# Pooled heads taken in pairs, and the pooled values summed on GpSimd

## The diff under test

Three things change. Heads 2i and 2i+1, whose pooled queries and keys lie on rows 0 to 63 and 64 to 127, are taken together in slots 2, 4, 6 and 8: their score matmuls alternate between the halves and write the two banks A0 and A1, their transposes and products with the values stand in the slot after, each head in its own bank, and VectorE and ScalarE take both heads in turn. The tiles of the band move from slots 9, 11, ... to 10, 12, .... Second, GpSimd sums the pooled values of every element; in the passes the half k = 1 is loaded over the normalised rows (prob_or_un, now four tiles wide) as soon as these are transposed, and not into the gated values at the end of the step. Third, GpSimd splits second-weight chunks 0 and 1 in the opening and chunks 2 to 7 behind the value sums of element 1.

```diff
-        SCORES_AT = [S0 + u for u in range(UD)] + [S0 + UD + 2 * i for i in range(NT)]
+        SCORES_AT = [2 + u for u in range(UD)] + [2 + UD + 2 * i for i in range(NT)]
-        POOLING = {2: [("v", 1)], 3: [("qk", 2)], 5: [("qk", 3)]}
+        POOLING = {3: 2, 5: 3}
             if opening(b):
                 return Y[u % 2], Y[2 + u % 2], P[u % 2]
+            if u < UD:
+                return A[u % 2], A[u % 2], A[u % 2]
             return A[0], A[1], A[1]
+        def raw_values(b, k):
+            if k == 0:
+                return x[0:GP, 0:4, :]
+            return (shared if opening(b) else prob_or_un)[0:GP, :].rearrange("p (r c) -> p r c", r=4)
+        def pair_at(b, s, lag):
+            return [u for u in range(0, UD, 2) if b is not None and SCORES_AT[u] + lag == s]
...
             def load_v(b, k):
                 if later(b):
-                    if k == 0:
-                        sp.wait_ge(uT_ps, 6 * b)
-                    else:
-                        sp.wait_ge(step_over, b)
+                    sp.wait_ge(uT_ps if k == 0 else unT_ps, 6 * b)
...
+            def pair_scores(b, u):
+                n = b * NU + u
+                if opening(b) and u >= 2:
+                    pe.wait_ge(shifted, n)
+                elif u >= 2:
+                    pe.wait_ge(normed, UD * b + u)
+                elif later(b):
+                    pe.wait_ge(uT_sb, 6 * b)
+                pe.wait_ge(qk_pooled, b * 4 + u // 2 + 1)
+                for t in range(2):
+                    for h in range(2):
+                        qk = qkd[D * h:D * h + D, u // 2, :]
+                        last = mm(banks(b, u + h)[0][0:GQ, t * G:(t + 1) * G], qk[:, t * GQ:(t + 1) * GQ], qk[:, 2 * GQ:GT], start=True, stop=True)
+                        if t == 1:
+                            last.then_inc(scores, 1)
...
                     for u in unit_at(b, m, s, LAG_AV):
                         unit_av(b, u)
+                    for u in pair_at(b, s, 1):
+                        unit_transpose(b, u)
                     if down:
                         mlp_down(m, s - LAG_DOWN, 0)
                     for u in unit_at(b, m, s, 0):
                         unit_scores(b, u)
+                    for u in pair_at(b, s, 0):
+                        pair_scores(b, u)
+                    for u in pair_at(b, s, 1):
+                        unit_transpose(b, u + 1)
                     if down:
                         mlp_down(m, s - LAG_DOWN, 1)
+                    for u in pair_at(b, s, 1):
+                        unit_av(b, u)
+                        unit_av(b, u + 1)
...
-            def pool_v(b, k):
-                dve.wait_ge(ld_vraw[k], 16 * (b + 1))
-                nc.vector.tensor_reduce(vd[:, k, :, 0:D], vraw[k].rearrange("p r (h c) -> p h c r", h=H), axis=AX.X,
-                                        op=ALU.add).then_inc(v_pooled, 1)
...
                 if u == 0 and later(b):
-                    dve.wait_ge(unT_ps, 6 * b)
+                    dve.wait_ge(v_pooled, 2 * b + 1)
...
-            def step(b, first=False):
+            def step(b):
+                if later(b):
+                    pool_v(b, 1)
+                    pool_v(b, 0)
+                if isinstance(b, int) and b == 1:
+                    for c in range(2, WCH):
+                        second_weights(c)
+                    pool.wait_ge(w2_split, WCH)
                 zero_rows(b)
...
+            def pool_v(b, k):
+                half = raw_values(b, k).rearrange("p (h r) c -> p h r c", h=2)
+                pool.wait_ge(ld_vraw[k], 16 * (b + 1))
+                pt(half[:, 0], half[:, 0], half[:, 1], ALU.add).then_inc(v_half, 1)
+                pool.wait_ge(v_half, 2 * b + (k if opening(b) else 1 - k) + 1)
+                pt(vd[:, k, :, 0:D], half[:, 0, 0].rearrange("p (h c) -> p h c", h=H), half[:, 0, 1].rearrange("p (h c) -> p h c", h=H),
+                   ALU.add).then_inc(v_pooled, 1)
```

More of the change, by code:

```diff
@@ L110, in fused_kernel @@
         lz = sb("lz", [128, 2, H])
-        prob_or_un = sb("prob_or_un", [128, 2 * DM])
+        prob_or_un = sb("prob_or_un", [128, 4 * DM])
         prob = [prob_or_un[:, H * LK * i:H * LK * (i + 1)] for i in range(3)]
-        probT = [sb(f"probT{i}", [128, 512]) for i in range(2)]
+        probT = [prob_or_un[:, DM * i:DM * (i + 1)] for i in range(2, 4)]
         xd = sb("xd", [GQ, 2, DM])
@@ L116, in fused_kernel @@
         x = sb("x", [128, 6, DM])
-        vraw = [x[0:GP, 0:4, :], shared[0:GP, :].rearrange("p (r c) -> p r c", r=4)]
         fa = sb("fa", [128, DM])
@@ L129, in fused_kernel @@
         rstd = sb("rstd", [128, 3, 2])
-        un = [prob_or_un[:, DM * i:DM * (i + 1)] for i in range(2)] + [p[:] for p in probT]
+        un = [prob_or_un[:, DM * i:DM * (i + 1)] for i in range(4)]
         xT = sb("xT", [128, KD, TAPS - 1 + N])
@@ L238, in fused_kernel @@
         S0 = 1
-        SCORES_AT = [S0 + u for u in range(UD)] + [S0 + UD + 2 * i for i in range(NT)]
+        SCORES_AT = [2 + u for u in range(UD)] + [2 + UD + 2 * i for i in range(NT)]
         LAG_SCALE, LAG_T, LAG_AV, LAG_DOWN = 1, 2, 3, 2
         CONV_AT = [22, 24, 26, 28]
-        POOLING = {2: [("v", 1)], 3: [("qk", 2)], 5: [("qk", 3)]}
-        POOLING_FIRST = {1: [("qk", 1)], 3: [("qk", 2)], 5: [("qk", 3)]}
+        POOLING = {3: 2, 5: 3}
+        POOLING_FIRST = {1: 1, 3: 2, 5: 3}
         WEIGHT_LOADS = {2: [0], 3: [1], 4: [2], 5: [3], 7: [4], 8: [5], 11: [8, 6], 12: [7]}
@@ L295, in unit_at @@
                 return [s - S0 - lag] if 0 <= s - S0 - lag < NU else []
-            return [u for u in range(NU) if b is not None and SCORES_AT[u] + lag == s]
+            return [u for u in range(UD, NU) if b is not None and SCORES_AT[u] + lag == s]
+        def pair_at(b, s, lag):
+            return [u for u in range(0, UD, 2) if b is not None and SCORES_AT[u] + lag == s]
         def mixed_banks(b, j):
@@ L357, in load_v @@
                 if later(b):
-                    if k == 0:
-                        sp.wait_ge(uT_ps, 6 * b)
-                    else:
-                        sp.wait_ge(step_over, b)
+                    sp.wait_ge(uT_ps if k == 0 else unT_ps, 6 * b)
                     sp.sem_inc(passed, 1)
-                sp.dma_start(vraw[k], v_pool[b, k]).then_inc(ld_vraw[k], 16)
+                sp.dma_start(raw_values(b, k), v_pool[b, k]).then_inc(ld_vraw[k], 16)
             def attend_loads(b):
@@ L369, in attend_loads @@
                     sp.dma_start(id_sb[:], ident).then_inc(ld_id, 16)
+                if later(b):
+                    load_v(b, 1)
                 load_v(b, 0)
@@ L379, in attend_loads @@
                 load_pair(b, 3)
-                if later(b):
-                    load_v(b, 1)
                 if not later(b):
@@ L444, in unit_scores @@
                 S = banks(b, u)[0]
[L445 to L468, removed]
@@ new lines, in unit_scores @@
+                if u == UD and not opening(b):
+                    pe.wait_ge(normed, UD * (b + 1))
+                t = u - UD
+                if opening(b) and t == 0:
+                    pe.wait_ge(ld_const, CONSTS)
+                QL, KL, landed, count = keys(b, t)
+                pe.wait_ge(landed, 48 * count)
+                mm(S[:, 0:H * LK], idb_sb[:], mask_sb[:, t:t + 1, :].to_broadcast([128, H, LK]),
+                   start=True, stop=False, skip_group_check=True)
+                S4 = S[:, 0:H * LK].rearrange("p (i j c) -> p j i c", i=H // 2, j=2)
@@ L469, in unit_scores @@
+                for i in range(4):
+                    half, first = 2 * i // (H // 2), 2 * i % (H // 2)
+                    for w in range(4):
+                        c = WK * (w // 2) + 32 * (w % 2)
+                        last = mm(S4[LQ * w:LQ * w + LQ, half, first:first + 2, :], QL[:, i, LQ * w:LQ * w + LQ],
+                                  KL[:, i, :, c:c + LK], start=False, stop=True, skip_group_check=True)
                 last.then_inc(scores, 1)
@@ L479, in unit_transpose @@
                         pe.wait_ge(x_sb, NT * b)
-                    elif u <= UD:
+                    elif u == UD:
                         pe.wait_ge(normed, UD * b + u)
-                    else:
+                    elif u > UD:
                         pe.wait_ge(x_sb, NT * b + u - UD)
@@ L682, in step @@
                             weight_sum(0)
[L683 to L687, removed]
+                        if s == LAG_T:
+                            pe.wait_ge(ld_id, 16)
+                        done = [s - 2, s - 1] if s % 2 == 0 and LAG_T <= s <= UD else [s - LAG_T] if s >= UD + LAG_T else []
+                        for u in done:
+                            unit_transpose(b, u)
+                        if s < UD and s % 2 == 0:
+                            pair_scores(b, s)
+                        elif UD <= s < NU and s != UD + 1:
                             unit_scores(b, s)
-                        if s >= LAG_T:
```

(81 more changed lines are left out.)

## The computation

```python
# layer 1: pooled attention (mean over 4 positions) plus attention in a band of |i-j| < 4
q_d, k_d, v_d = (a.reshape(B, H, S // 4, 4, D).mean(axis=3) for a in (q, k, v))
out_up = np.repeat(sm_attn(q_d, k_d, v_d), 4, axis=2)       # softmax over 144 pooled positions
scores = np.where(mask, scale * np.matmul(q, k.transpose(0, 1, 3, 2)), -1e9)
out = out_up + softmax(scores) @ v
# layer 2: mixing by Fourier transforms, then an MLP 512 -> 2048 -> 512
u = x + np.real(np.fft.fft(np.fft.fft(x, axis=1), axis=2))
un = (u - mean(u)) / np.sqrt(var(u) + 1e-6)
y = u + np.maximum(un @ w_ch1, 0.0) @ w_ch2
# layer 3: gate = sigmoid of a causal convolution of 5 taps over the positions
return (gate * (y @ w_val)) @ w_out
```

## Where the time went without the edit

| | before |
|---|---|
| median of three runs | 800.3 us |
| profiled execution, its own time / its span | 802.28 us / 800.5 us |
| TensorE matmul busy | 734.2 us, 92% |
| VectorE busy | 405.5 us, 51% |
| ScalarE busy | 192.2 us, 24% |
| GpSimd busy | 130.1 us, 16% |
| mean granted TensorE clock | 0.968 of full |
| pooled scores, line 453, banks A (three passes) | 96 records, 17.1 us |
| up and down matmuls, lines 544 and 561 | 1536 records each, 215.1 and 215.6 us |
| 12 up matmuls in a slot at the full clock, up to the last end (140.25 us) | 1.64 us |
| one chunk of second weights on GpSimd, start to start (129.47 to 136.71 us) | 7.24 us |
| VectorE's second value sum in the second pass, at 318.20 us | 3.73 us |
| TensorE waiting for the first pooled values in the opening | 6.9 us |

### Profiler output for the unedited kernel

One profiled execution on the slowest core, in us unless ns is written; L12 is line 12 of the kernel. 1 busy time (PEld: TensorE's weight loads), 2 busy tenths in 40 slices (PEclk: granted clock), 3 DMA queues, 4 the chain that ended last, 5 costly groups with the idle time before them and its releaser, 6 DMA issues.

```text
span 800.5 us, 15627 instructions
## 1 busy us (share of the span) xinstructions
PE 734.2 (92%) x5960; PEld 545.5 (68%) x5960; DVE 405.5 (51%) x931; ACT 192.2 (24%) x417; POOL 130.1 (16%) x118
## 2 busy tenths in 40 slices
PE   2757867999999998999999998999999999999998
PEld 2634445777777676777776676787776677777776
DVE  4446586543553874643544783643643771113552
ACT  1635431222212122222212131222212132111101
POOL 8001579920200200000200300000100300000000
PEclk9999657999999999999999999999999999999999
DMA  9993138022000017212001107213000000000001
GB/s 260 292 256 78 50 114 190 18 57 62 17 1 31 31 34 190 44 48 69 17 1 30 30 29 195 44 31 85 18 1 1 1 30 31 1 1 1 2 15 45
DMA packets 42096, 49.07 MB, mean 61 GB/s; under 512 B 4784, under 2 KB 35568, under 8 KB 40944
## 3 DMA queue, kind: packets, MB, share of 16 engines
q1 hardware_dynamic: 32608, 31.06, 16.1%
q10 hardware_dynamic: 9424, 17.06, 6.9%
HBM read 43.38 MB, written 4.72 MB: 60 GB/s over the span
## 4 chain that ended last, share of the span: by engine, by line
PE 75%; DVE 9%; SPq 5%; issue 5%; DMA 3%; POOL 3%; ACT 1%; DVEq 0%; POOLq 0%; ACTq 0%
PE P L544 23%; PE Y L561 21%; PE P L674 4%; PE Y L674 4%; PE Y L663 4%; PE A L570 3%; SPq L419 2%; SPq L423 2%; PE A L531 2%; PE A L524 2%; PE A L514 2%; DMA kl<-qk_win 2%; PE A L453 2%; PE A L624 1%; DVE prob_or_un L1068 1%
## 5 line engine op out<-in xcount | busy, mean ns | idle before, releaser
L544 PE MATMUL P<-unT,w_wv 128*128 128x288 f16 x1536 | 215.1, 292 | 9.0 <-issue 4.5
L561 PE MATMUL Y<-hT,w 128*128 128x288 f16 x1536 | 215.6, 287 | 1.5 <-DVE xT L1124 1.5
L1103 DVE SCALAR_TENSOR_TENSOR hT<-P,hT 128x288 f16<-128x288 f32 x128 | 58.3, 456 | 262.7 <-ACT hT L784 262.7
L544 PEld LDWEIGHTS P<-unT,w_wv 128*128 128x128 f16 x1536 | 150.4, 100 | 55.4 <-issue 11.9
L561 PEld LDWEIGHTS Y<-hT,w 128*128 128x128 f16 x1536 | 145.0, 98 | 46.0 <-issue 7.0
L784 ACT ACTIVATE hT<-P 128x288 f16<-128x288 f32 x128 | 52.4, 410 | 201.0 <-PE P L544 200.9
L1139 DVE SCALAR_TENSOR_TENSOR gate<-xT,cw,gate 128x288 f32<-128x288 f32 x128 | 66.4, 519 | 4.5
L755 ACT ACTIVATE prob_or_un<-prob_or_un 73x288 f32<-73x288 f32 (+1 forms) x52 | 23.3, 448 | 130.0 <-DVE prob_or_un L976 130.0
L1264 POOL MEMSET x<- 1x512 f32 x4 | 2.1, 516 | 289.4 <-ACT x L773 289.4
L570 PE MATMUL A<-sdft,pair_or_folded 128*128 128x289 f32 (+5 forms) x102 | 32.7, 443 | 2.3 <-DVE pair_or_folded L1033 2.3
L674 PE MATMUL P<-shared,wo 128*128 128x288 f32 x128 | 32.1, 409 | 0.7 <-DVE shared L1151 0.5
(11 more groups left out here) (167 smaller groups left out, 865.3 us busy)
## 6 DMA issues: line engine op xcount, KB each, us to landing
kl<-qk_win SPq DMA_DIRECT2D x38, 140.0 KB, 6.0
ql<-qk_win SPq DMA_DIRECT2D x19, 256.0 KB, 5.7
vl<-v_win SPq DMA_DIRECT2D x72, 65.0 KB
pair_or_folded<-qk_pool SPq DMA_DIRECT2D x8, 580.0 KB, 5.2
pair_or_spectrum<-qk_pool SPq DMA_DIRECT2D x8, 580.0 KB, 5.9
out<-ot ACTq DMA_DIRECT2D x32, 144.0 KB, 1.8
w_wv<-w_ch ACTq DMA_DIRECT2D x4, 1024.0 KB, 11.5
w<-w_ch ACTq DMA_DIRECT2D x4, 1024.0 KB, 12.6
```

What stands on the lines that cost most here:

```text
L544: last = mm(P[s % 2][:, 0:HN], w1s(k, f, wt), unT[:, ut, k, ha * HN:(ha + 1) * HN], start=k == 0 and wt + ut == 0, stop=k == KD - 1 and wt ...
L561: last = mm(Y[d][:, 0:HN], w2s(f, d, wt), hT[s % 3][:, ht, :], start=f == 0 and wt + ht == 0, stop=f == KF - 1 and wt == 1)
L1103: nc.vector.scalar_tensor_tensor(out=hT[s % 3][:, 1, :], in0=P[s % 2][:, 0:HN], scalar=0.0, in1=hT[s % 3][:, 0, :], op0=ALU.max, op1=ALU.s ...
```

## On the chip

Run time went down by 1.7%.

The kernel takes 787.21 us after the change (median of four, 786.93 to 787.5) against 801.72 us before on the same chip (799.42 to 803.4): a ratio of 0.9826, 95% interval 0.9801 to 0.9851, so 14.5 us or 1.7% faster.

A forecast was written before the change was run, and what follows sets the result against it. Past the opening the prediction took TensorE as the bound. From 800.3 us it took 4.5 us for the first pass's stall and 6 us for the pairs, giving 789.8; it predicted 790 us, range 783 to 797.

The forecast's parts named there:

- a stall at the start of the first pass: First pass, third group of hidden columns: moving VectorE's sum to GpSimd removes TensorE's idle and slow matmuls, 4.5 us, once.
- the pairs: Scores of two heads on two 64-row halves, twelve pairs in the three passes: taken as 6 us saved.
- the opening: Stretch before the first pass, DMA engines 0.98 busy for 40 us: stays as is, within 1 us either way.
- The later passes: Passes after the first: no such wait for the sums; their 2.31 us of starting idle is issue and stays.
- overlap: Pair scores in the passes: if both halves run at once, about 0.7 us for 1.28, up to 7 us.
- changeovers: Pair scores in the passes: if the halves don't overlap, only changeovers go, about 2 us.
- The way in which it could have been slower: Every pass: late GpSimd values or weights delay the first pair's averages and slow the clock, about 809 us; slower 0.05.

## Afterwards

### Why the prediction was right, and where it was not

The forecast was 790 us, from 783 to 797, faster by over 0.5% with a chance of 0.83; 787.21 us lies within it. Three terms made it: 4.5 us for a stall at the start of the first pass, 6 us for the pairs, nothing for the opening.

**The main cause** is that TensorE sets the pace of the passes, and the two halves of the change together take idle time and matmul time off it. Alone, they bring little: with only the sums moved to GpSimd the kernel took 796.47 us, with only the heads paired 798.39 us, against 801.5 us before; together 787.21 and 787.6 us. The parts add up to 8.1 us, the whole is 14 us. Most of the difference lies in the first pass: 187.81 us before, 186.96 with the sums alone, 187.52 with the pairs alone, 180.87 and 180.96 us with both; in the profiled executions that is 5.8 us of the 9.1 by which the whole exceeds its parts, and 2.0 us more lie in the opening. Of the 15.4 us between the two profiles, 4.9 are a stall of the first pass that is gone, about 6 are what the pairs leave after a new wait, and 4.8 are a shorter opening, for which no term was forecast; what else the second and third pass give and take comes to half a microsecond lost.

**The stall of the first pass, 4.5 us forecast, 4.9 measured, right in size and short in its reason.** VectorE summed the pooled values ahead of the first hidden columns; TensorE idled 3.75 us and then ran 12 matmuls in 3.06 us instead of 1.64. After the change both are gone, and the pass is 6.94 us shorter, 4.9 us more than the 2.1 us by which a pass gets shorter by its pairs (below). The prediction put this down to moving the sum to GpSimd. That alone doesn't do it: with the sums moved and the heads left in slots 1, 2, 3, ..., the first head's subtraction must wait 3.81 us for GpSimd, since it writes over the raw values, TensorE idles 2.67 us and the slow matmuls (3.09 us) are back. With the pairing the first scores come one slot later, in slot 2: there the subtraction waits 0.39 us for GpSimd, and TensorE not at all. That the slot does it is read from these timelines; no run moved single heads to slot 2. The pairs alone don't do it either: the idle time is then 4.79 us. The later passes were given nothing for the sums, since VectorE's second sum held nothing up there before the change. Beside the pairs it would have: with the pairs alone TensorE waits 1.50 us for it in every pass, which the sums on GpSimd avoid.

**The pairs, 6 us forecast.** The mechanism held. On the two 64-row halves the eight matmul records of two heads take 0.71 us; made to use one half they take 1.20 us. The kernel then took 793.14 us, but 4.2 of those 6 us lie in its opening and only 1.3 to 1.9 in the passes, so the overlap is shown by the slots and not by the total. Two slots with a pair take 8.19 us for 8.93 (8.68 on one half), four times a pass and in three passes 12 x 0.74 = 8.9 us: 5.9 of overlap and 3.0 of changeovers, which the prediction had weighed as alternatives and which come together. "TensorE: Matmul & The Clock Gate" of the Trainium skill, in its section "Why this matters for your kernels", states that matmuls with few rows run concurrently when each lands in a distinct row group; the trace agrees, with 0.71 us on two halves against 1.20 us on one.

Not all of it stayed. The prediction took from the tiles' move by one slot no cost at all, and there was one: the down matmuls of the second half, in slot 18, need output banks that VectorE empties in that slot. Before the change a band tile's product with the values stood ahead of them and covered this; after it those stand in odd slots, and TensorE idles 1.42 us a pass, 4.3 us in three. With the tiles one more slot later this wait is gone from the passes and the kernel takes 783.27 us, 4.1 us less. Against it stands a wait of 0.58 us a pass for the first head's transposed weights, seen before the change and gone. So a pass gains 4 x 0.74 - 1.42 + 0.58 = 2.1 us, as the stretch from its start to its first transform shows (102.00 us before, 99.93 after, second pass), and three passes 6.3 us: near the forecast by luck, as a larger saving and a wait that it did not have nearly cancel.

**The opening, within 1 us forecast, failed.** "The opening, whose transfers keep the DMA engines 0.98 busy for 40 us, should stay as it is": it ended 4.79 us earlier, 4.91 us in a second profile. That the DMA engines are full says nothing of which transfer comes first. Before the change ScalarE issued the tables of the transforms and a chunk of weights at 46.86 and 47.72 us, ahead of the last tiles' keys (48.94 and 51.04 us), and TensorE waited 4.84 us for those keys; after it ScalarE comes to them at 50.70 us, when all but the last transfers of keys (51.47 us) are out, and the wait is gone. TensorE is 3.64 us ahead at that tile, the fourth (59.20 us for 62.84), and not 4.84, among other things because it waits longer for the keys of the second (4.01 us for 3.01); the other 1.15 us come behind it. In eight traces the wait is there exactly when the tables go out before 50 us (once, at 49.16 us, with the heads in pairs too). With the opening alone put back to single heads its first pass began at 119.71 us and the kernel took 789.69 us, 2.1 to 2.5 us more than the change, with intervals that overlap. That the order of loads is the cause is argued from these traces, not shown by a run that moves it alone, and part of the 4.8 us, 2 to 3 us, varies between kernels whose openings are alike.

**What took some back, and was not in the sum.** The second pass is only 0.84 us shorter, not 2.1. At its end VectorE and GpSimd collide (last section) and TensorE starts its last group of closing matmuls 0.88 us later, counted from the start of the first: 20.09 us before, 20.97 after; and the loop's turn costs 2.55 us for 2.22. TensorE's idle time there, 1.22 us for 0.34, is that long only where VectorE was held up: here and in the second profile of this kernel (1.16 us). The third pass starts at the full clock in this profile (24 up matmuls in 3.11 us for 4.68) but waits 0.63 us in them. The opening and the passes, in the spans: 4.79 + (2.1 + 4.9) + 0.8 + 2.8 = 15.4 us. So 787.21 us came out near the forecast although one of its three terms, nothing for the opening, failed by 4.8 us, and another was right in its total alone.

The way in which it could have been slower, values or weights coming late from GpSimd in every pass, did not come: GpSimd's chunks came in time, and its sums cost TensorE 0.40 us in the first pass only. It was a near thing: with the sums moved and no pairs, GpSimd's sum cost TensorE 2.67 us in the first pass.

### What to carry to other kernels

When work moves to another engine, look up not only the wait that goes but the first reader or overwriter on the new path, and how much later than the old one it stands: the sums' move gained 5 us with the first user in slot 1, and 11 us on top of the pairs, with the first user in slot 2. In the profiles 3.1 to 3.2 us of that lie in the opening, whose length also varies for other reasons, and the rest in the passes. When work is shifted by a slot, list what stood in that slot ahead of each wait of the bound engine, as it may have hidden a wait for free; here a shift by one slot cost 1.42 us a pass. Matmuls of 64 rows are worth pairing on the two halves where their results can go to two banks.

### What the runs showed of the hardware

**VectorE and GpSimd hold each other up, for as long as a whole instruction.** Timeline of VectorE and GpSimd at the end of the second pass, after:
```profile
458.81 4.33 DVE L1171 SCALAR_TENSOR_TENSOR gate<-xT,cw,gate 128x288 f32<-128x288 f32 x4
460.48 2.35 POOL L1356 TENSOR_TENSOR prob_or_un<-prob_or_un 72x1024 f32<-72x1024 f32 x1 [11.42 <-DMA prob_or_un<-v_pool]
```
and what the profile says of these VectorE instructions alone (minimum, median and maximum in ns):
```profile
L1171 DVE SCALAR_TENSOR_TENSOR gate<-xT,cw,gate x5: 518/519/2673, 458.0 to 460.5; 128x288 f32<-128x288 f32 x5
```
Four taps take 2.18 us everywhere else and 4.33 us here: one of them took 2,673 ns for 519, over the whole of GpSimd's addition, which began beside it. In the second profile of this kernel the same four took 4.28 us. In the kernel with the opening's heads one by one, at the same place of the first pass, it was GpSimd that paid:
```profile
285.00 2.62 POOL L1352 TENSOR_TENSOR prob_or_un<-prob_or_un 72x1024 f32<-72x1024 f32 x1 [11.53 <-DMA prob_or_un<-v_pool]
```
It took 2.62 us for 2.35 while VectorE's four took their 2.18. Which of the two pays goes by when the addition begins. The last of the four taps starts 1.66 us behind the first. In the two places where the addition began 1.62 and 1.67 us behind the first tap, before the last tap or within 0.01 us of it, VectorE paid with a whole addition. In eight places of five kernels, the one shown among them, it began 1.73 to 1.94 us behind, when the last tap was running, and GpSimd paid: it took 2.67 us where it began first and 2.45 where it began last, in order, as if it waited for the rest of the tap. At 2.10 and 2.17 us, when the taps were over or nearly so, it took its usual 2.36 us. So the one that starts second waits, as far as these starts show; no run shifted the addition on purpose, and a tenth of a microsecond decides between 0.3 us on GpSimd and 2.15 us on VectorE. The "GPSIMD Engine Reference" of the Trainium skill, in its section "Key points", says that the two engines share their interfaces to SBUF and contend where a VectorE instruction has two inputs there, as these taps have; the traces agree, with 2,673 against 519 ns. In the first pass a VectorE instruction with one input in PSUM, that of the hidden columns at 122.14 us, ran beside GpSimd's addition from 121.58 to 123.93 us in its usual 0.46 us.

**The clock after an idle stretch is not the same each time.** 36 up matmuls at the start of the second pass took 6.25 us after the change, behind 2.47 us of idle time, and 4.66 us in the kernel with the single-head opening, behind 2.39 us. Over 20 us from there the granted clock was 0.91 in the first and 1.00 in the second, so part of the stretch ran at the lower level of 1.2 GHz. In the third pass after the change, behind 2.55 us, 24 of them took 3.11 us, where 4.68 stood before. That is 1.6 us a pass between kernels that do the same work there, as much as several terms of the sum above.
